# A recurrence kernel with narrower transposes of the state and of k and b, and another order of three groups of transposes

## The diff under test

The kb tile and the state are turned from 104 rows with a 104x104 identity (`turned`). On TensorE, a's transposes move from behind b's to behind the state's; v's move from behind the update of z to ahead of it; kb's move from ahead of the update to behind y's second part, and wait for the copy of v's result instead of the copy of kb's guarding v's. ACT copies r_t and vp_t ahead of kb_n; DVE scales k, a, b instead of k, b, a. The load of the next v waits for the update too.

```diff
--- before.py
+++ after.py
@@ -142,6 +142,7 @@
     P = 128
     C = 32
     HP = 64
+    HW = HP + D
     NC = S // C
     NU = NC
     LAG = 8
@@ -365,6 +366,7 @@
                 cv = chunk(s - 1 - LAG)
                 if cv is not None and cv + RV < NC:
                     sp.wait_ge(vt_full, cv + 1)
+                    sp.wait_ge(z_full, cv + 1)
                     load_v(cv + RV)
                 u = unit(s - 1)
                 if u is not None:
@@ -572,11 +574,6 @@
                         rows = slice(be * HP + C, be * HP + 2 * C)
                         act.activation(vp[rows, c % RV, :, :, 0:D], p0[rows, :, 0:8 * D].rearrange("p i (h d) -> p i h d", d=D),
                                        ACT.Copy).then_inc(p_out, 1)
-                if u is not None:
-                    act.wait_ge(kbn_full, u + 1)
-                    if u >= RK:
-                        act.wait_ge(y_full, last_use(u - RK) + 1)
-                    act.activation(kb_n[:, u % RK], free(p3[:], 0, [[P, 8], [HP, 2], [1, D]]), ACT.Copy).then_inc(kbn_out, 1)
                 ur = unit(s - R_LAG)
                 if ur is not None:
                     act.wait_ge(r_full, ur + 1)
@@ -586,16 +583,21 @@
                         rows = slice(x * HP, (x + 1) * HP)
                         act.activation(r_t[rows, (ur // 2) % RR, ur % 2, :, x].rearrange("p n b c t -> p n (b c t)"),
                                        p1[rows, 1].rearrange("p (n t) -> p n t", t=P), ACT.Copy).then_inc(r_out, 1)
-                if s == 0:
-                    load_side(a, "a", 1, a_in)
-                if u is not None and u >= R_LAG and u % 2 == 1 and u // 2 + 2 < NU // 2:
-                    load_side(w, "w", u // 2 + 2, w_in)
                 if c is not None:
                     act.wait_ge(vt_full, c + 1)
                     if c:
                         act.wait_ge(ar_full, c)
                     act.activation(vp_t[:].rearrange("p n t -> p (n t)"), p3[:].rearrange("p a n -> p (a n)"),
                                    ACT.Copy).then_inc(vt_out, 1)
+                if u is not None:
+                    act.wait_ge(kbn_full, u + 1)
+                    if u >= RK:
+                        act.wait_ge(y_full, last_use(u - RK) + 1)
+                    act.activation(kb_n[:, u % RK], free(p3[:], 0, [[P, 8], [HP, 2], [1, D]]), ACT.Copy).then_inc(kbn_out, 1)
+                if s == 0:
+                    load_side(a, "a", 1, a_in)
+                if u is not None and u >= R_LAG and u % 2 == 1 and u // 2 + 2 < NU // 2:
+                    load_side(w, "w", u // 2 + 2, w_in)
                 cy = chunk(s - LAG - 1)
                 if cy is not None and cy % 2 == 1:
                     act.wait_ge(y_done, cy + 1)
@@ -655,12 +657,14 @@
                 if u is not None:
 
                     decay = r_scan[:].rearrange("p (n c) t -> p n c t", c=2)
-                    for half, bank, full, done in ((0, p2[:, 1], k_full, k_scaled), (1, p3[:, 1], b_full, b_scaled)):
+                    def scale(half, bank, full, done):
                         dve.wait_ge(full, u + 1)
-                        if half == 0 and u:
-                            dve.wait_ge(g_full, u)
                         dst = free(kb_t[:], half * C, [[HP, 8], [4 * P, 2], [1, C]])
                         dve.tensor_tensor(dst, bank.rearrange("p (n c t) -> p n c t", c=2, t=C), decay, ALU.mult).then_inc(done, 1)
+
+                    if u:
+                        dve.wait_ge(g_full, u)
+                    scale(0, p2[:, 1], k_full, k_scaled)
                     dve.wait_ge(a_full, u + 1)
                     dve.wait_ge(e_done, u + 1)
                     if u >= RA:
@@ -668,6 +672,7 @@
                     dve.scalar_tensor_tensor(out=a_t[:, u % RA].rearrange("p n b c t -> p (n b c t)"), in0=p2[:, 0], scalar=-1.0,
                                              in1=e_t[:, u % RE].rearrange("p n b c t -> p (n b c t)"), op0=ALU.mult,
                                              op1=ALU.mult).then_inc(a_scaled, 1)
+                    scale(1, p3[:, 1], b_full, b_scaled)
                 n = wsg_tile(s)
                 if n is not None and n < TT - 1:
                     low_wsg(n)
@@ -759,6 +764,12 @@
                     last = pe.transpose(bank[:, n * P:(n + 1) * P], tile, ident[:])
                 return last
 
+            def turned(bank, tiles):
+
+                for n, tile in enumerate(tiles):
+                    last = pe.transpose(bank[:, n * P:n * P + HW], tile, ident[0:HW, 0:HW])
+                return last
+
             def four(buf, half):
                 return [buf[:, 4 * half + j].rearrange("p i d -> p (i d)") for j in range(4)]
 
@@ -794,9 +805,7 @@
                 if un is not None:
                     pair = un // 2
                     wait_raw(pe, "w", w_in, un)
-                    if c:
-                        pe.wait_ge(vt_out, c)
-                    elif u is not None:
+                    if u is not None:
                         pe.wait_ge(w_moved, 2 * un)
                         pe.wait_ge(kbn_out, u)
                     transposes(p3[:, 0], four(raw["w"][pair % 2], un % 2)).then_inc(w_full, 1)
@@ -809,11 +818,9 @@
                     wait_raw(pe, "k", k_in, u)
                     transposes(p2[:, 1], four(raw["k"][pair % 2], u % 2)).then_inc(k_full, 1)
                     if un is None:
-                        pe.wait_ge(vt_out, c)
+                        pe.wait_ge(kbn_out, u)
                     wait_raw(pe, "b", b_in, u)
                     transposes(p3[:, 1], four(raw["b"][pair % 2], u % 2)).then_inc(b_full, 1)
-                    wait_raw(pe, "a", a_in, u)
-                    transposes(p2[:, 0], four(raw["a"][pair % 2], u % 2)).then_inc(a_full, 1)
                 if c is not None:
                     if c:
                         pe.wait_ge(z_done, c)
@@ -832,8 +839,11 @@
                     if c >= 2:
                         pe.wait_ge(ar_done, c - 1)
                     for be in range(2):
-                        last = transposes(p1[:, be], [z[:, be, 2 * n:2 * n + 2].rearrange("p x d -> p (x d)") for n in range(4)])
+                        last = turned(p1[:, be], [z[0:HW, be, 2 * n:2 * n + 2].rearrange("p x d -> p (x d)") for n in range(4)])
                     last.then_inc(s_full, 1)
+                if u is not None:
+                    wait_raw(pe, "a", a_in, u)
+                    transposes(p2[:, 0], four(raw["a"][pair % 2], u % 2)).then_inc(a_full, 1)
                 if c is not None:
                     pe.wait_ge(x_out, 2 * c + 2)
                     pe.wait_ge(x_moved, 2 * c + 2)
@@ -877,15 +887,22 @@
                     if c is not None:
                         pe.wait_ge(s_out, c + 1)
                     transposes(p1[:, 1], [raw_r[:, 2 * h:2 * h + 2].rearrange("p x d -> p (x d)") for h in range(4)]).then_inc(r_full, 1)
-                if u is not None:
-                    pe.wait_ge(k_scaled, u + 1)
-                    pe.wait_ge(b_scaled, u + 1)
-                    pe.wait_ge(w_moved, 2 * min(u + 2, NU))
-                    for c2 in range(2):
-                        last = transposes(p3[:, c2], [kb_t[:, c2, q, :] for q in range(4)])
-                    last.then_inc(kbn_full, 1)
+                def turn_v():
+                    if u is not None:
+                        pe.wait_ge(w_moved, 2 * min(u + 2, NU))
+                        pe.wait_ge(b_scaled, u + 1)
+                    elif c:
+                        pe.wait_ge(vt_out, c)
+                    if wsg_tile(s) is not None:
+                        pe.wait_ge(gm.wsg_lo, wsg_tile(s) + 1)
+                    for n in range(2):
+                        last = transposes(p3[:, n], [vp[:, c % RV, n, 2 * h:2 * h + 2].rearrange("p x d -> p (x d)") for h in range(4)])
+                    last.then_inc(vt_full, 1)
+
                 if c is not None:
                     pe.wait_ge(p_out, 2 * c + 2)
+                    if u is not None:
+                        turn_v()
                     pe.wait_ge(kbn_out, units_of(c)[1] + 1)
                     for h in range(H):
                         uh = units_of(c)[h // 4]
@@ -894,16 +911,8 @@
                             last = pe.matmul(p0[bi * HP:bi * HP + D, be, h * D:(h + 1) * D], kb_n[rows, uh % RK, par, h % 4, bi, :],
                                              vp[rows, c % RV, bi, h, 0:D], start=True, stop=True)
                     last.then_inc(z_full, 1)
-                if c is not None:
-                    if u is not None:
-                        pe.wait_ge(kbn_out, u + 1)
-                    elif c:
-                        pe.wait_ge(vt_out, c)
-                    if wsg_tile(s) is not None:
-                        pe.wait_ge(gm.wsg_lo, wsg_tile(s) + 1)
-                    for n in range(2):
-                        last = transposes(p3[:, n], [vp[:, c % RV, n, 2 * h:2 * h + 2].rearrange("p x d -> p (x d)") for h in range(4)])
```

(13 more changed lines are left out.)

## The program it belongs to

```python
for t in range(S):
    y[:, :, t] = np.einsum('bhd,bhde->bhe', rt, state)
    Sa = np.einsum('bhde,bhe->bhd', state, at)
    state_decay = state * wt[:, :, None, :] - np.einsum('bhd,bhe->bhde', Sa, bt)
    state = state_decay + np.einsum('bhd,bhe->bhde', vt, kt)
...
x = _moe_ref(x=x, **moe_kwargs)
return _moe2_ref(x=x, **moe2_kwargs)
```

## Baseline

| | before |
|---|---|
| median of 3 runs | 845.48 us |
| lowest, highest | 841.79, 845.68 us |
| the profiled execution's own time | 842.96 us |
| its span | 841.2 us |
| TensorE matmul busy in the span | 775.2 us (92%) |
| DVE, ACT, GpSimd busy | 533.7, 395.4, 297.0 us |
| granted TensorE clock, mean | 0.961 of full |

### Its profile

The page is one execution under the profiler, slowest core; times in us unless marked ns, Lnnn a source line. Parts: engine busy times, 40 slices in busy tenths (PEclk is TensorE's granted clock), DMA queues, the critical chain, the costliest instruction groups (busy, mean ns, idle before and its releaser), DMA issues.

```text
span 841.2 us, 27176 instructions
## 1 busy us (share of the span) xinstructions
PE 775.2 (92%) x11941; PEld 718.9 (85%) x11941; DVE 533.7 (63%) x802; ACT 395.4 (47%) x545; POOL 297.0 (35%) x548
## 2 busy tenths in 40 slices
PE   4766998999999897988898999999999999999998
PEld 4666887888888786777788999999999999999998
DVE  5985676776877664343458479524785347753485
ACT  2223434444354344454455177711877127661285
POOL 5188883681870888850011200202003020030200
PEclk9988988999999999898999999999999999999999
DMA  8996755766666557346160010100101001100001
GB/s 113 142 138 97 125 98 113 134 106 124 111 118 111 91 121 139 67 94 152 37 200 1 1 39 19 48 1 1 38 22 46 1 1 38 51 16 1 1 1 47
DMA packets 242977, 58.93 MB, mean 70 GB/s; under 512 B 229392, under 2 KB 239020, under 8 KB 242860
## 3 DMA queue, kind: packets, MB, share of 16 engines
q1 hardware_dynamic: 195148, 48.34, 29.4%
q10 hardware_dynamic: 47712, 8.85, 6.6%
HBM read 43.01 MB, written 14.16 MB: 68 GB/s over the span
## 4 chain that ended last, share of the span: by engine, by line
PE 49%; POOL 27%; DMA 8%; SPq 6%; issue 5%; DVE 3%; ACT 2%; ACTq 0%; POOLq 0%; DVEq 0%
PE p L1118 42%; POOL t_pair L501 8%; POOL t_half L498 8%; POOL t_half L501 5%; POOL prod L498 5%; PE p L1210 3%; SPq L412 2%; PE p L759 1%; SPq L286 1%; DMA t_pair<-m_scratch 1%; DMA stage<-in_moe_w_sg_dram 1%; SPq L318 1%; DMA t_pair<-m_more 1%; DMA t_scratch<-t_pair 1%; SPq L377 1%
## 5 line engine op out<-in xcount | busy, mean ns | idle before, releaser
L1433 POOL TENSOR_TENSOR big<-stage,big 128x1024 fp32r<-128x1024 f32 x12 | 28.7, 2396 | 251.0 <-DVE stage L1373 251.0
L1118 PE MATMUL p<-xs,w 128*128 128x384 f32 x560 | 110.1, 335 | 0.0
L1118 PE MATMUL p<-wsg_hi,big 128*128 128x384 f32 x384 | 98.5, 335 | 2.2 <-ACT stage L1272 1.8
L1118 PEld LDWEIGHTS p<-xs,w 128*128 128x128 f32 x560 | 98.5, 188 | 0.3
L498 POOL TENSOR_TENSOR t_half<-t_pair 128x30 f32<-128x30 f32 (+14 forms) x120 | 67.6, 563 | 69.5 <-DMA t_pair<-m_more 40.5
L1118 PE MATMUL p<-wo,big 128*128 128x320 f32 x576 | 87.3, 309 | 0.0
L1118 PEld LDWEIGHTS p<-wo,big 128*128 128x128 f32 x576 | 85.3, 188 | 1.2 <-issue 1.2
L501 POOL TENSOR_TENSOR t_pair<-t_pair,t_half 128x30 f32<-128x30 f32 (+14 forms) x120 | 69.1, 576 | 9.4
L1118 PEld LDWEIGHTS p<-wsg_hi,big 128*128 128x128 f32 x384 | 69.6, 188 | 3.1 <-ACT stage L1272 2.5
L535 ACT ACTIVATE x_sb<-p 32x320 f32<-32x320 f32 x48 | 20.5, 427 | 109.5 <-PE p L825 108.9
L1282 ACT ACTIVATE big<-tmp 128x768 fp32r<-128x768 f32 x16 | 13.6, 848 | 95.5 <-DVE tmp L1393 95.5
(11 more groups left out here) (158 smaller groups left out, 1713.5 us busy)
## 6 DMA issues: line engine op xcount, KB each, us to landing
raw_r<-in_r_dram SPq DMA_DIRECT2D x48, 80.0 KB, 3.4
x_scratch<-y_t ACTq DMA_DIRECT2D x48, 80.0 KB
vp<-in_v_dram SPq DMA_DIRECT2D x88, 40.0 KB, 2.5
out_dram<-stage SPq DMA_DIRECT2D x11, 320.0 KB, 2.3
stage<-in_moe_w_sg_dram SPq DMA_DIRECT2D x6, 384.0 KB, 4.3
tmp<-x_scratch SPq DMA_DIRECT2D x3, 768.0 KB, 4.4
raw_b<-in_b_dram SPq DMA_DIRECT2D x24, 80.0 KB
stage<-in_b_dram SPq DMA_DIRECT2D x20, 80.0 KB, 3.0
```

The lines of the kernel that those rows point to most:

```text
L1118: last = pe.matmul(out_of(p, half), l, r, start=step == 0 and first, stop=step == steps - 1 and not part)
L1433: pool.tensor_tensor(dst, src, hi.bitcast(F32), ALU.subtract).then_inc(sem_, 1)
```

## Forecast, written ahead of the run

TensorE was taken to set the pace in about 16 full steps, 74 to 313 us. Savings of 3, 4 and 2 us, together 9, of which about 8 expected, gave 837.5 us from 845.5, range 832 to 845.

## Measured

Change in run time: +1.9%.

The changed kernel takes 859.93 us (median of 5, 856.15 to 868.27) against 845.48 us: a ratio of 1.019 with a 95% interval of 1.015 to 1.024. It is slower, by 1.9% in the ratio and by 14.5 us in the medians. The run that was profiled is the slowest of the five (868.27 us, span 866.5; the others took 856.15 to 860.47), so its trace shows more loss, 25.3 us of span, than the median has; the ratios and medians, not the spans, say how much each cause is worth.

The account below looks back on a forecast made before the run.

Parts of the forecast that it names:

- The first 74 us wait for loads as before: Start of the kernel, ahead of the steps where all inputs are still being turned: no change, still waiting for loads.
- Columns: 16 transposes a step with 104 moving columns, not 128: 12 ns each, 0.2 us a step, 3 us in 16 steps.
- a's transposes in the hole in front of p: Full steps: a's four transposes fill TensorE's wait for ACT's x_sb before L844, 6.0 us in all; 4 us won.
- v's no longer behind the kb_n copy: Full steps: v's transposes skip the 2.0 us wait for ACT's copy, a_t comes one DVE operation earlier; 2 us won.
- those 8 us: Whole kernel: the gain expected from terms of together 9 us, taking 845.5 to 837.5 us.
- The strongest way to the other side: Full steps: late ACT copies stall TensorE before kb's transposes, columns bring nothing; 11 us lost against 6 won; slower 0.12.

## Looking back

### Why the prediction was wrong

The main cause of the loss: DVE now scales b after a, so in steps 0 to 7, which only prepare, kb's transposes wait 1.43 us for b in seven of the eight, from the first on, and with that hole TensorE stayed at its lower clock level, 1.2 GHz, in the profiled execution until the recurrence began. A step there took 10.26 us instead of 6.47, all of the difference in slower matmuls (the kernel before had a hole as long, 1.58 us, at the upper level, and kept that level), and the first product of a and z started at 94.87 us instead of 74.45. That execution was the slowest of five, so the others (856.15 to 860.47 us against its 868.27) lost less; how their first steps went is not known, as they left no trace.

Three kernels show it. With the old DVE order put back, the changed kernel took 848.33 us instead of 859.93 (1.008 of the kernel before instead of 1.019). The kernel before with the new DVE order alone took 848.17 to 855.60 us, 1.011 of its own time. And the changed kernel with eight useless transposes added ahead of kb's in each of steps 0 to 7 took 844.88 us (1.003), though kb's transposes still waited for b there, so most of the cost was the low clock. At the full clock, the new DVE order alone cost only 0.6 us a step (7.07 against 6.47 us). The second cause is the 104 rows: alone in the kernel before they cost 0.5% (847.16 against 843.21 us), and taking them out of the change gave 0.7% back, at a lower clock again.

Point by point:

- "The first 74 us wait for loads as before." This is the step that failed. The prediction looked only at the steps where everything runs, and did not ask what the reordered DVE operations do in steps 0 to 7, which have no state, no v and no y on TensorE. There a's transposes are still the last thing ahead of kb's, so moving b's scaling behind them puts it on the path. What the runs showed in its place: 20.4 us of the 25.3 us by which the profiled spans differ were lost in just this stretch. The old trace had it in view: b's scaling ran under a's transposes (13.88 to 14.57 us), and kb's followed without a hole in steps 0 and 1, while the clock rose; and 3.2 us of TensorE's standing there were already waits for DVE's scaling, not for loads.
- Columns: 12 ns for each transpose were forecast (from 60 ns for a product of g, where 30 of them in 2.00 us are 67); at the full clock kb's eight take 0.83 us after (119.61 to 120.44) against 0.96 before (129.36 to 130.32), 16 ns each. The size was about right, and with the 104 rows alone the 16 full steps took 241.7 us instead of 244.4 in the one trace. Yet that kernel was 0.5% slower: in the same trace it lost 5.6 us before its first product of a and z, with as much standing as before and a mean clock of 0.83 instead of 0.91. That narrower transposes could touch the clock was not asked.
- a's transposes in the hole in front of p, and v's no longer behind the kb_n copy: the mechanism was right. The weight loads' wait for x_sb fell from 6.0 to 2.4 us, the one for kb_n is gone, and the three shortest full steps take 12.92 to 13.17 us instead of 13.56 to 13.57. At 0.4 to 0.6 us for each of 16 steps that would be 6 to 10 us, the size that was forecast. The saving is read from the steps, as the matmuls' own rows show next to no wait for x_sb in either kernel (0.9 us before, 1.2 after).
- That those 8 us would reach the end: no trace shows it. All 16 steps took 244.4 us before, 245.7 after, and 244.6 (74.08 to 318.63) in the changed kernel with the eight transposes added; the three traced kernels without the new order on TensorE and ACT took 241.7 to 244.4 us for them, the five with it 242.0 to 249.6. With the transposes added, TensorE's waits for t_sb and raw_r together were 26.4 us between 76 and 410 us, against 10.4 before:

```profile
PE p L854 <- DMA t_sb<-t_scratch: 12.3, 3, 6.3
PE p L764 <- DMA raw_r<-in_r_dram: 10.5, 5, 3.9
...
PE p L854 <- DMA t_sb<-t_more: 3.6, 2, 2.4
```

In the changed kernel as it is, they were only 8.3 us, but there the clock was lower: the mean granted clock was 0.89 in its 16 steps and 0.83 in the eight that follow, against 0.92 in both before. One of the waits can be followed by the clock time: p of the fifth chunk waited 3.32 us before and began at 142.73 us; in the kernel with the transposes added it waited 6.26 us and began at 143.43. GpSimd's elimination and its DMAs by way of DRAM set that moment (before, the result is written from 134.37 us and read back from 137.63 us), and a TensorE that comes 2 us sooner waits 3 us longer. After both waits the low clock follows, as the lengths of the next groups show (1.29 and 1.60 us for the products that take 0.76). These are the kernel before and then the one with the transposes added:

```profile
142.73 1.29 PE L844 MATMUL p<-x_sb,t_sb 64*32 64x80 f32 x32 [3.32 <-DMA t_sb<-t_scratch]
143.94 1.97 PE L857 MATMUL p<-r_t,vp_t 128*64 128x64 f32 x32
```

```profile
143.43 1.60 PE L854 MATMUL p<-x_sb,t_sb 64*32 64x80 f32 x32 [6.26 <-DMA t_sb<-t_scratch]
144.96 1.80 PE L867 MATMUL p<-r_t,vp_t 128*64 128x64 f32 x32
```

- The strongest way to the other side was taken to be ACT's copy of v's result being late, 0.7 us a step. It was late only now and then: 0.7 us in all after the change. The loss that was named came from elsewhere, so that its some 850 us lie on the right side is luck.

What stays open: how the 0.8% that is left with the old DVE order divides. The 104 rows cost 0.5% alone and 0.7% within the change, so the new order on TensorE and ACT is worth between nothing and 0.3% of loss, which the intervals do not resolve. That the 104 rows go with a lower clock is measured (0.939 to 0.954 over ten whole executions, 0.951 to 0.972 over sixteen of the kernel before); why is open: that the narrower transposes themselves do it, or the pauses that come where they end sooner, was not separated. Where in the kernel it is lost is seen in one trace of each kernel only, and the clock's course differs from one execution to the next (the changed kernel's five runs range over 12 us).

The Trainium skill, "TensorE: Matmul & The Clock Gate", section "What's actually happening", says that "the default state is throttled, and activity releases the throttle". The traces agree: the kernels start at the lower level, and with the hole filled by work that nobody needs, g's products ran at the upper one in all eight steps, while with the hole open seven steps passed at the lower one, 10.26 against 6.90 us a step. They also show that not all work released it: with the hole open, the level did not rise in the 8.83 us of matmuls without a break from one hole to the next.

### What to carry to other kernels

When an engine's operations are reordered for the steady state, walk through the steps that fill the pipeline as well: there the work that was to hide the wait is missing. A small hole that is there from the first step on can cost several times what it lasts if TensorE's clock does not rise over it (3.8 us a step here for 1.43 us), while in the kernel before holes as long, which came after the rise, cost only themselves; compare the lengths of one and the same group of products across the stretch (3.68 against 2.00 us), and test it by filling the hole with work that changes nothing. And before a saving on a busy engine is counted, look for transfers that arrive at a fixed time further on.

### What was not expected of the hardware

The granted clock reads 1.00 from 0 to 88 us in the changed kernel although every group there takes its length of the lower level (g 3.68 us; a recorded 0.50 goes with 3.68 us and a recorded 1.00 with 2.00 us elsewhere). The kernel before shows it too: its 16 transposes from 11.03 us take 3.67 us, and 16 such take 1.97 us from 135.62. Before the first recorded change the column is not to be trusted; lengths are.

The slow steps were alike to the hundredth of a microsecond: seven kb groups in a row from 16.32 to 77.88 us, 10.25 to 10.27 us apart, with the same hole of 1.43 us. With the same hole but 128 rows (the orders changed, the rows not) or with DVE's order alone, some of the steps rose to the full clock. So a hole of this length does not hold the clock down always; in the profiled execution of the change it did. Nor does the upper level always outlast one: with DVE's old order put back, the products of g that follow a hole of 1.64 us and kb's transposes at 36.84 us took 3.45 us.

Transposes alone raise the clock. In the kernel before, TensorE stood 4.36 us up to 63.11 us and then did nothing but transposes, 0.85 us for four from one group to the next; by 66.45 us four took under half a microsecond (66.45 to 66.89). The windows (columns as above) have the two levels:

```profile
63.20:66.30 3.10, 3.10 (x15) 3.10 (x16) 1.02 (x2) 1.06 (x2) 2.47 (x9) 0.50 0.74 113
66.60:68.00 1.40, 1.33 (x13) 1.09 (x10) 1.40 (x3) 0.04 (x1) 1.17 (x4) 1.00 0.38 62
```

The Trainium skill, "TensorE: Matmul & The Clock Gate", says in "Part 4: PE-mode transpose" that the full rate does not engage for transpose mode. For these float32 transposes of 128x128 it did, 0.85 us against 0.44 for four, and the measurement decides; the trace calls them MATMUL and does not tell whether the mode was on.
